# Attention and two feed-forward layers on one core: the order of a slot's down sums, and copies that span two PSUM banks

**Profile.** How to read it: one execution, slowest core, us unless ns; L and a number is a source line. 1 busy time by engine, 2 the same in 40 slices (tenths; PEclk the granted TensorE clock), 3 DMA queues, 4 the chain that set the end, 5 groups by cost and what they waited for, 6 DMA issues and landing times.

```text
span 860.6 us, 15925 instructions
## 1 busy us (share of the span) xinstructions
PE 831.4 (97%) x5996; PEld 789.6 (92%) x5996; DVE 638.4 (74%) x954; ACT 532.6 (62%) x1106; POOL 65.7 (8%) x84
## 2 busy tenths in 40 slices
PE   6999899999999999999999997999999999999998
PEld 5888798899998999999999987899899999999998
DVE  6999888788866588835698878887645698454873
ACT  7999977665757665556755655565545555444542
POOL 5656410000000000000000000000000000000000
PEclk9999999999999999999999998999999999999999
DMA  8789936987747676666778379887766776566884
GB/s 194 187 195 209 213 117 236 367 308 274 281 153 288 254 286 255 232 217 236 278 271 331 124 257 396 279 322 259 265 234 250 281 271 246 187 238 238 312 313 150
DMA packets 67845, 215.31 MB, mean 250 GB/s; under 512 B 6240, under 2 KB 19392, under 8 KB 56512
## 3 DMA queue, kind: packets, MB, share of 16 engines
q1 hardware_dynamic: 67776, 214.38, 72.3%
HBM read 150.91 MB, written 63.44 MB: 249 GB/s over the span
## 4 chain that ended last, share of the span: by engine, by line
PE 59%; DMA 6%; DVE 2%; ACT 1%; issue 1%; SPq 0%; DVEq 0%; ACTq 0%
PE ps_u L908 20%; PE ps_d L997 14%; PE ps_d L981 13%; PE ps_y L945 7%; PE ps_h L908 6%; DMA ring<-wi_kept 5%; DMA wo_kept<-wt 1%; DVE wt L1702 0%; DVE graw L1780 0%; ACT wt L1200 0%; ACT wc L1157 0%; DVE wc L1667 0%; DVE xsum L1852 0%; DVE wsum L1630 0%; SPq L543 0%
## 5 line engine op out<-in xcount | busy, mean ns | idle before, releaser
L908 PE MATMUL ps_u<-xs_hi,ring 128*128 128x384 f32 x896 | 235.9, 339 | 3.7 <-DMA ring<-wi_kept 2.6
L908 PEld LDWEIGHTS ps_u<-xs_hi,ring 128*128 128x128 f32 x896 | 162.7, 188 | 8.3 <-DMA ring<-wi_kept 4.2
L908 PE MATMUL ps_u<-xs_lo,ring 128*128 128x384 f32 x448 | 150.9, 337 | 0.0
L908 PE MATMUL ps_h<-xs_hi,wc 128*128 128x384 f32 x392 | 115.5, 342 | 7.7 <-ACT hsum L1269 6.9
L997 PE MATMUL ps_d<-ring,gr 128*128 128x256 f32 x1008 | 122.1, 283 | 0.0
L997 PEld LDWEIGHTS ps_d<-ring,gr 128*128 128x128 f32 x1008 | 121.9, 192 | 0.0
L981 PE MATMUL ps_d<-gr,ring 128*128 128x384 f32 x672 | 118.5, 334 | 0.0
L981 PEld LDWEIGHTS ps_d<-gr,ring 128*128 128x128 f32 x672 | 116.6, 188 | 0.5 <-issue 0.5
L1780 DVE TENSOR_TENSOR graw<-graw,ps_u 128x384 f32<-128x384 f32 x90 | 49.5, 552 | 75.2 <-PE ps_u L908 75.2
L1337 ACT ACTIVATE gr<-hsum 128x768 fp32r<-128x768 f32 x64 | 54.1, 845 | 56.8 <-DVE hsum L1827 32.0
L908 PEld LDWEIGHTS ps_h<-xs_hi,wc 128*128 128x128 f32 x392 | 72.9, 190 | 13.3 <-ACT hsum L1269 7.6
(11 more groups left out here) (132 smaller groups left out, 1412.8 us busy)
## 6 DMA issues: line engine op xcount, KB each, us to landing
ring<-wo_kept SPq DMA_DIRECT2D x56, 1024.0 KB, 5.6
ring<-wi_kept SPq DMA_DIRECT2D x30, 1024.0 KB, 6.7
ring<-wi_kept SPq DMA_DIRECT2D x30, 768.0 KB, 4.3
wo_kept<-wt SPq DMA_DIRECT2D x16, 1024.0 KB, 6.0
wi_kept<-wc SPq DMA_DIRECT2D x14, 1024.0 KB, 5.2
wi_kept<-wc SPq DMA_DIRECT2D x14, 768.0 KB, 6.9
i_stage<-in_w_in SPq DMA_DIRECT2D x18, 512.0 KB, 7.6
o_stage<-in_w_out SPq DMA_DIRECT2D x16, 512.0 KB, 4.4
```

What stands on the lines that cost most here:

```text
L908: mm = pe.matmul(o, w[a][:, c * P:(c + 1) * P], xs[x][:, X_SLOT[k], c, :], start=(k in FRESH and c == 0 and q == 0), stop=(c == 1 and q == ...
```

**Old kernel.**

| what | value |
|---|---|
| median of three runs | 863.24 us (859.97 to 864.45) |
| the profiled execution: time, span | 862.39 us, 860.6 us |
| TensorE (PE) busy | 831.4 us, 97% of the span |
| VectorE (DVE), ScalarE (ACT) busy | 638.4 us (74%), 532.6 us (62%) |
| chain that ended last | PE 59%, DMA 6%, DVE 2%, ACT 1% |
| window 40 to 80 us, busy | ACT 40.00, DVE 38.12, PE 38.21 us |
| window 500 to 520 us | PE busy 16.01 us, granted clock 0.96, DMA share 0.74 |
| window 520 to 540 us | PE busy 19.29 us, granted clock 0.87, DMA share 1.00 |
| window 600 to 860 us | PE busy 256.72 us, granted clock 1.00 |
| SyncE issues the stores of down sums (`wo_kept<-wt`) | 509.12, 517.56, 531.74 us |
| their median from issue to landing, 500 to 560 us | 8.0 us |

**Computes.**

```python
# q, k, v: (4, 8, 576, 64); w_in (512, 2048), w_out (2048, 512) for each layer
q_d, k_d, v_d = means of q, k, v over groups of 4 positions
out = repeat(softmax(scale * q_d @ k_d.T) @ v_d, 4)            # pooled attention, 144 x 144
out += softmax(where(|i - j| < 4, scale * q @ k.T, -1e9)) @ v  # band attention, 576 x 576
x = out laid out as (2304, 512)
h = x @ w_in;   x = where(h > 0, h, exp(min(h, 0)) - 1) @ w_out    # layer 0
h = x @ w_in2;  y = (s * max(h, 0)**2 + b) @ w_out2                # layer 1
```

**Patch.** The two 512-column copies of the transposed band probabilities become one copy over both banks, and the two 288-column copies of the pooled ones become one; for that the transposes of group 3 write at the same column as those of group 2. In layer 1 the sums of slot 25's `w_out` leave `opening_slots` and stand in slot 26, behind the split of slot 27's weights, on ScalarE and VectorE alike. In layer 0's slot 2, copy 4, the addition of product 2 and the maximum of the ELU come earlier, and copy 6 stands ahead of the next slot's weights in all of layer 0's slots. The semaphore counts of the copies stay as they were (one copy adds two).

```diff
--- before.py
+++ after.py
@@ -780,9 +780,8 @@
                 for x, t in enumerate(tiles):
                     mm = pe.transpose(bank[0:WIN, x * P:(x + 1) * P], prob[:, u, t, :], ident[:])
                 if group >= 2:
-                    base = P if group == 2 else 0
                     for m in range(NM):
-                        mm = pe.transpose(bank[0:KD, base + m * 2 * QD:base + (m + 1) * 2 * QD],
+                        mm = pe.transpose(bank[0:KD, P + m * 2 * QD:P + (m + 1) * 2 * QD],
                                           probd[:, slot, m, (group - 2) * KD:(group - 1) * KD],
                                           ident[0:2 * QD, 0:2 * QD])
                 mm.then_inc(turned, 1)
@@ -1217,20 +1216,16 @@
                 i = n * CH + u
                 n1, u1 = n + (u + 1) // CH, (u + 1) % CH
                 n2, u2 = n + (u + 2) // CH, (u + 2) % CH
-                act.wait_ge(turned, 4 * i + 1)
+                act.wait_ge(turned, 4 * i + 2)
                 act.wait_ge(values_ready, i + 1)
-                act.activation(probt[0:WIN, 0:4, :].rearrange("p t x -> p (t x)"), ps_t[0:WIN, 0, :], ACT.Copy).then_inc(turn_copied, 1)
-                act.wait_ge(turned, 4 * i + 2)
-                act.activation(probt[0:WIN, 4:8, :].rearrange("p t x -> p (t x)"), ps_t[0:WIN, 1, :], ACT.Copy).then_inc(turn_copied, 1)
+                act.activation(probt[0:WIN, 0:8, :].rearrange("p t x -> p (t x)"),
+                               ps_t[0:WIN].rearrange("p b x -> p (b x)"), ACT.Copy).then_inc(turn_copied, 2)
                 if left >= 1:
                     exp_band(n1, u1, last_tiles)
-                act.wait_ge(turned, 4 * i + 3)
+                act.wait_ge(turned, 4 * i + 4)
                 act.activation(probt[0:WIN, 8, :], ps_t[0:WIN, 0, 0:P], ACT.Copy)
-                act.activation(probdt[0:KD, 0].rearrange("p h a -> p (h a)"),
-                               ps_t[0:KD, 0, P:P + 2 * SD], ACT.Copy).then_inc(turn_copied, 1)
-                act.wait_ge(turned, 4 * i + 4)
-                act.activation(probdt[0:KD, 1].rearrange("p h a -> p (h a)"),
-                               ps_t[0:KD, 1, 0:2 * SD], ACT.Copy).then_inc(turn_copied, 1)
+                act.activation(probdt[0:KD].rearrange("p k h a -> p k (h a)"),
+                               ps_t[0:KD, :, P:P + 2 * SD], ACT.Copy).then_inc(turn_copied, 2)
                 if left >= 1:
                     exp_pooled(n1, u1)
                 if left == 1:
@@ -1422,26 +1417,31 @@
                     copy_product(sl, 1)
                     hi_g(sl - 1, 0)
                     copy_product(sl, 5)
-                    if p == PLAIN:
+                    if sl == PLAIN:
                         hi_w_sums(sl - 1)
                     hi_w_out(sl)
-                    if sl == PLAIN:
+                    if blk == 0:
                         copy_product(sl, 6)
                     if split_next:
                         hi_w_in(sl + 1, 0)
-                    if sl != PLAIN:
+                    if blk > 0:
                         copy_product(sl, 6)
                     if refill:
                         hi_x(blk + 1, 1)
                     if split_next:
                         hi_w_in(sl + 1, 1)
+                    if sl == NB * FP + PLAIN:
+                        hi_w_sums(sl - 1)
                     if refill:
                         hi_x(blk + 1, 5)
                     middle(sl, 1)
                     if refill:
                         hi_x(blk + 1, 6)
+                    if sl == PLAIN:
+                        copy_product(sl, 4)
                     hi_g(sl, 1)
-                    copy_product(sl, 4)
+                    if sl != PLAIN:
+                        copy_product(sl, 4)
                     hi_w_sums(sl)
                     if refill:
                         hi_x(blk + 1, 3)
@@ -1899,7 +1899,6 @@
                 sum_w_out(sl)
                 relu_square(sl + 1, 0)
                 lo_w_sums(sl)
-                sum_w_out(sl + 1)
 
             def woven_block(blk):
                 if blk == NB:
@@ -1924,21 +1922,30 @@
                     lo_w_out(sl)
                     if split_next:
                         lo_w_in(sl + 1, 0)
+                    if p == PLAIN:
+                        lo_w_in(sl + 1, 1)
                     if sl == PLAIN:
-                        lo_w_in(sl + 1, 1)
+                        add(sl, 2)
+                        elu_max(sl, 1)
                     else:
                         add(sl, 3)
+                    if sl == NB * FP + PLAIN:
+                        sum_w_out(sl - 1)
+                        add(sl, 7)
+                        relu_square(sl, 1)
+                        lo_w_sums(sl - 1)
                     sum_w_out(sl)
-                    if sl != PLAIN:
+                    if p != PLAIN:
                         add(sl, 7)
-                    if layer == 1:
+                    if layer == 1 and p != PLAIN:
                         relu_square(sl, 1)
-                    if split_next and sl != PLAIN:
+                    if split_next and p != PLAIN:
                         lo_w_in(sl + 1, 1)
                     if refill:
                         lo_x(blk + 1, 1)
-                    add(sl, 2)
-                    if layer == 0:
+                    if sl != PLAIN:
+                        add(sl, 2)
+                    if layer == 0 and sl != PLAIN:
                         elu_max(sl, 1)
                     if refill:
                         lo_x(blk + 1, 5)
```

**Forecast.** The prediction took ScalarE as busy throughout the attention, VectorE almost as full, and TensorE as stopped at layer 1's opening: 863.2 - 0.5 - 3 - 1.5, about 858.2 us, range 853.5 to 863 us.

**Outcome.** Slower: a run takes 0.51% more time than it did.

The kernel with the change takes 866.25 us (median of 20 runs, 863.34 to 872.6), the kernel before 862.3 us on the same chips (20 runs). The ratio is 1.0051 with a 95% interval of 1.0035 to 1.0067: slower by 0.51%. The profiled execution took 868.71 us with a span of 866.9 us; it is one of the slower half of the 20, so the 6.3 us between the two profiled spans is more than the change costs.

The account below looks back on a forecast made before the run.

Parts of the forecast that it names:

- The step that failed: Attention: two merged copies in each of 16 pairs save at most 1.6 us on ScalarE, counted as 0.5 us.
- The second stop at the opening of layer 1: Slot 27: TensorE waits some 3 us again behind slot 25's late store, with some loss of clock; net gain 3 us.
- 528 to 530: Opening of layer 1: the time in us when the store of slot 25's sums was expected to land.
- strongest way to the other side: Slot 27: store landing at 534 or after, 8 us stop, lower clock, 866 us; slower by over 0.5% given 0.07.
- Layer 0: First layer: earlier copies 4 and 6 take 1.5 of 2.2 us of TensorE's three waits for ScalarE's product copies.

Follow-up runs that it names:

- the moves alone: The changed kernel with both merges undone, leaving only the moves in the two woven blocks; 860.27 us, ratio 0.9972.
- the layer 0 moves alone: The kernel before with copies 4 and 6, the addition of product 2 and the ELU maximum earlier in layer 0; 859.63 us, ratio 0.9965.

**Why the prediction was wrong.**

The prediction was 858.2 us, 5 us faster than the 863.2 of before; the change measured 866.25 against 862.3 us, slower by 0.51% or 4.4 us, outside the range of 853.5 to 863.

**The step that failed: "Two merges in each of 16 pairs save at most 1.6 us... I count 0.5 us."** This treated the attention as bound by ScalarE's work alone and left out what the merge does to the wait ahead of it. That is the main cause of the measured outcome. One copy over two banks can start only when both groups of transposes are done; two copies let the first run beside the second group. Raising that wait alone, with all four copies kept, took 869.27 us, a ratio of 1.0088 (1.0056 to 1.012), and the mean period of a pair went from 5.98 to 6.31 us. The first merge alone took a ratio of 1.0041 with 6.30 us a pair, the second alone 0.9994 with 5.96 us. In one pair of the changed kernel the loop through TensorE and ScalarE takes 3.11 us (copy, exponentials, copies), 1.93 us (value products and pooled scores) and 1.12 us (transposes to copy), 6.16 us together, above ScalarE's own 5.96.

The trace of the kernel before could have told this. Its first copy started at 70.44, and the transposes of the second group ended at 70.69: a copy that must wait for them starts 0.25 us later or more, in each pair, while the list of ScalarE's idle times shows nothing.

Over the five profiles with the raised wait the time from the start to the store of slot 0's down sums, just behind the attention, is 137.53 us in the mean, over the five without it 131.87: 5.7 us. Of these, 1.4 us are there when the first copy starts, 3.2 us come over the next twelve pairs, 0.27 us in each, and 1.0 us behind them. TensorE's granted clock around the end of the attention (98 to 126 us) was 0.89 in the mean with the raised wait and 0.90 without, so the clock is not what makes these 5.7 us.

**What the merges save was sized about right.** From one start to the next the merged first copy holds ScalarE 0.93 us where the two held 0.95, and the merged second 0.53 where they held 0.58. The Trainium skill, "ScalarE: Activation LUTs", section "What `ACT_TABLE_LOAD` costs", gives such an instruction 186 ns and 0.833 ns a column, with 93 ns of overlap between neighbours. The trace agrees in the durations (0.61 us for 512 columns; 1.02 us for 1024, where the figures give 1.04). An estimate from the page's figures is that a merge saves 93 ns; the starts show 0.02 and 0.05 us, and the measurement decides.

**The clock at the end of the attention was not foreseen.** In the profile of the changed kernel the granted clock was 0.51 and 0.50 over 110 to 114 and 114 to 118 us. Its 20 executions fall into two groups of ten: those with a mean granted clock of 0.992 or more took 864.3 us in the mean, those with 0.982 to 0.988 took 869.3. The raised wait goes with the lower clock: a mean of 0.988 or less was seen in 24 of 52 executions of the five kernels that have it, and in 8 of 100 of the five that do not. Among executions of 0.992 or more the changed kernel took 864.3 us in the mean and the kernel before 862.2 (37 executions), 2.1 us apart; the rest of the loss goes with the larger share of executions at a lower clock.

How the late attention brings the clock down is not shown. TensorE's waits for ScalarE's copy in the last pairs, where the split of the first inputs stands ahead of the copy, are not enough. In the changed kernel they were 1.60 and 1.25 us, and the clock had fallen before the second: the eight transposes ahead of it took 1.92 us, where the eight of the pair before took 1.04. With both merges and no moves they were 1.70 and 1.25 us, and the granted clock stayed at 1.00. The Trainium skill, "TensorE: Matmul & The Clock Gate", section "What's actually happening", says of the number of slow matmuls at a kernel's start that "it's run-variable". That sentence is about a start; that a fall in the middle of a kernel differs from execution to execution is what the two groups of ten show.

**The second stop at the opening of layer 1 was foreseen, its size too small.** The prediction took away a stop of TensorE of 4.7 us and the lower clock behind it, about 7 us, and put a stop of about 3 us in its place, net 3 us gained. The new stop measured 6.3 us in the changed kernel and 5.5 with the moves alone. The chain in the changed kernel:

```profile
522.28 0.35 SPq L476
...
522.67 0.52 SPq L482
...
523.90 1.79 SPq L464
...
525.74 9.55 DMA wo_kept<-wt
...
535.37 0.07 ACT wt L1199
...
537.77 2.29 PE ps_h L907 x6
```

The order of events was as told. SyncE's held-back issues (522.28 to 525.69) stand ahead of the store of sums, which then takes 9.55 us beside them, where 8.0 was the median that was used. It lands at 535.29. The forecast was 528 to 530 with an attention as long as before; shifted by the 4.7 us that the kernel was late at slot 24 this is 533 to 535. With the moves alone it landed at 528.20, in a kernel that was 1.65 us early there. TensorE stood before the product at 531.5 and, with the moves alone, at 525.2; shifted in the same way both are 526.8, where 527 was forecast.

The mis-sized terms are two others. The wait was summed short: ScalarE's conversion, affine step and copy 1 put 2.48 us between the landing and TensorE's restart, so that a landing at 529 and TensorE's arrival at 527 make 4.5 us, not 3. And the lower clock came back in full: over 500 to 560 us the granted clock was 0.96, 0.87 and 1.00 in the three stretches of 20 us before, and 1.00, 0.92 and 0.91 in the changed kernel, 3.4 us of full clock lost in both. Over three profiles with the moves slots 24 to 27 take 39.46 us in the mean, over six without them 38.54: 0.9 us lost for a forecast gain of 3. With the moves alone they take 38.65, inside the 38.25 to 38.94 of the six, so what is shown is that nothing was gained; the loss rests on the two profiles with a late attention. Issuing the weights' store and load ahead brought it to 37.00.

The prediction's strongest way to the other side was a store landing at 534 or after, with a stop of 8 us and 866 us in the end. Landing and time came out so, but by luck: the store was late because the attention was, and the stop was 6.3 us.

**Layer 0 was right.** The forecast was 1.5 us from three waits of TensorE for product copies, 2.2 us together. The profiles show 1.8 us over slots 0 to 7, and the layer 0 moves alone took a ratio of 0.9965 (0.9934 to 0.9996).

**The sum.** 5.7 us lost up to the store of slot 0's sums, 1.8 won in layer 0, 0.9 lost at the opening: 4.8 us slower, beside 4.4 measured. The terms are means of a few single executions that differ among themselves by up to 5 us, so the closeness is in part luck. What stays open is why the ratios of the separate parts (first merge 1.0041, second 0.9994, moves 0.9972) multiply to only 1.0007, and those of both merges together (1.0047) and of the moves to 1.0019. Their intervals are near 0.002 wide on each side. Whether the moves make the clock fall more often behind a late attention was not settled: a mean clock of 0.988 or less was seen in 14 of 26 executions with the raised wait and the moves, and in 10 of 26 with the raised wait and no moves.

**What to carry to other kernels.**

Merging two copies into one also merges their waits: before doing it, follow the loop that goes through the producer and back, and compare its length with the busy time of the limiting engine. An engine that is busy all the time hides a second limit just below it. The end of the last producer, beside the start of the first copy, tells how much room there is: here there was none. Where a step is moved later, list what stands behind it in the order of every other engine, the DMA-issuing one too. Taking away a wait for a buffer pays only if the next use of the same buffer does not then wait for the transfer that was moved.

**What the runs showed of the hardware.**

A ScalarE copy of 70 partitions by 1024 columns over two PSUM banks runs as one instruction in 1.02 us, at the rate of the 512-column ones (0.61 us, starts 0.48 us apart), so that most of what looks like a fixed cost in the durations is overlapped. The mean granted clock of one and the same kernel, 0.982 to 0.994 from execution to execution, went with times 5 us apart, more than the change itself. Two kernels with nearly the same waits of TensorE in the last pairs of the attention (1.60 and 1.25 us; 1.70 and 1.25 us) had a granted clock of 0.51 and of 1.00 over 110 to 114 us. A store of 1 MB landed in 6.01 us where 0.5 MB had been issued 2.4 us ahead of it, and in 9.55 us behind 2.8 MB issued in the 3.5 us before.
